# Attention probabilities in one packed tile: exponentials in two pieces, one block-diagonal global matmul, odd value tiles copied on chip

## The chip, the core and the metric

The kernel runs on one core of a Trainium2 chip. The metric is device time in microseconds of one execution; lower is better. The engines are named as in the profile: PE (matmul), PEld (its weight loads), DVE (vector), ACT (scalar, exponentials), POOL (general), SP (issues DMAs). They run side by side and meet at semaphores.

## The reference

```python
k_all = concat([k_g, k_l]);  v_all = concat([v_g, v_l])          # 32 global and 512 local tokens
out_g = softmax(scale * q_g @ k_all.T) @ v_all
s_ll  = where(|i - j| <= 32, scale * q_l @ k_l.T, -1e9)          # window of 32 to each side
s_lg  = scale * q_l @ k_g.T
out_l = softmax(concat([s_lg, s_ll])) @ concat([v_g, v_l])       # 4 batches, 8 heads, head_dim 64
x = concat([out_g, out_l]) as [2176 tokens, 512]
# soft mixture of experts: logits = x @ phi; softmax over tokens -> slot inputs,
# 8 experts with 4 slots each (relu(s @ w1[e]) @ w2[e]), softmax over slots -> x
# feed-forward: h = x @ w_in; (h - tanh(h)) @ w_out
```

All tensors are float32. The change touches the first part alone.

## The kernel before

The attention is cut into units. A batch has ten: eight local units, one for each head (units 0 to 3 and 5 to 8), and two global ones (4 and 9), in which four heads' global queries are computed together. Local tokens are handled in eight blocks of 64 queries. A block sees 128 local keys (64 and 32 to each side) and the 32 global keys, 160 columns in all. Blocks 2j and 2j+1 lie on the lower and upper 64 partitions of one tile, so a head's scores are a tile of 128 partitions by 4 groups of 160 columns, 640.

What a local unit does, engine by engine:

- PE, `scores` (L515): for two heads at once, 16 matmuls with K = 64 (the head dimension) into PSUM banks 0 to 3 (L534). For a global unit L525.
- DVE, `maxima` (L1031): adds the mask from PSUM into the tile `sc` (L1046), takes the maximum of each group of 160 into `mx` (L1051). There are four `sc` and four `mx`; the mask waits until the transposes of the head four before have read theirs (L1044).
- POOL, `lower` (L430): subtracts the maxima (L435).
- ACT, `probs` (L858): the exponential in place, one instruction of 640 elements (L866).
- PE, `turn_probs` (L538): four transposes of 128 columns (L544, L554) into bank 4, and two of 64 columns (L550), one for each half of the tile, into bank 5. They carry the probabilities of the global keys.
- ACT, `out_probs` (L868): copies both to the tile `eT`: 64x256 of bank 5 (L872), 128x512 of bank 4 (L874).
- PE, `weigh` (L557): two matmuls with the global values, K = 64 (rows 64), 130 columns each (L576), then eight of 64 queries by 65 columns with the value tiles (L585). A value tile has a column of ones, which gives the softmax's sum. Before the last two of them it takes the waits for the scores that it writes next: the banks must be free, that is, the mask of the unit before must be done (L508).
- DVE, `normalise` (L1054): reciprocal of the sum (L1058, L1060) and the product into x (L1068).

Blocks of even number start on a tile of 128 keys, odd ones in the middle. So the values lie in SBUF twice: five tiles `ve` from key 0, 128, ... and four tiles `vo` shifted by 64, both in `vv` and both loaded from HBM (L314, 1170 KB for four heads). The global values `vg` (L315, 130 KB) are laid out with zeros, so that one matmul of K = 64 serves the two groups of a half tile.

PE's order in slot k of a batch: turn unit k+1, weigh unit k, then the scores of a unit five ahead (in six of the ten slots). ACT in slot k: copies of unit k, exponential of unit k+2. DVE in slot k: normalise unit k, mask and maximum of unit k+5. POOL in slot k: lowers unit k+5, and behind slots 4 and 9 it issues four small DMAs each that spread the global rows into x (L425). Three passes run in a loop (batches 1 to 3), the fourth behind it. SP issues all loads in one queue, each behind a wait for the tile that it overwrites; the loads of expert weights are in the same queue (L335, L344 and on).

At the start PE runs dummy matmuls (`stay_awake`, L491), four of 512 columns before it waits for the constants, and one before each of the first three scores (L612).

Of the kernel before, what the change touches and what calls it, by code (L numbers as in the profile page):

```python
# [6 lines left out]
F32 = mybir.dt.float32  # L7
# [21 lines left out]
def constants(scale):  # L29

    c = np.zeros((P, C_END), np.float32)
    c[:, C_ID:C_ID + P] = np.eye(P)
    q = np.arange(P)[:, None] % 64

    a = np.concatenate([np.arange(128), np.full(32, -1)])[None, :]
    seen = (a < 0) | ((q <= a) & (a <= q + 2 * WINDOW))
    upper = np.arange(P)[:, None] >= 64
# [12 lines left out]
    c[:, C_ONE] = 1.0  # L50
    c[:, C_OWN:C_OWN + 2] = row[:, None] // 32 == np.arange(2)[None, :]
    return c


def program(nc, q_t, k_t, qg_t, v_t, vg_t, phi, w1, w2, w_in, w_out, const, out, small=SMALL):
# [15 lines left out]
    with ctx:  # L71
# [36 lines left out]
        vv = [place("vv0", [P, 4, 9, D + 1], F32)]  # L108
        vg = [place("vg0", [2 * SG, 4, 2, D + 1], F32)]
        early = at[0]  # L110
        vv.append(place("vv1", [P, 4, 9, D + 1], F32))
        vg.append(place("vg1", [2 * SG, 4, 2, D + 1], F32))
        ve = [v[:, :, 0:5] for v in vv]
        vo = [v[:, :, 5:9] for v in vv]
        sc = [place(f"sc{n}", [P, 640], F32) for n in range(4)]
        eT = [place(f"eT{n}", [P, 768], F32) for n in range(2)]
        scg = place("scg", [P, SL + SG], F32)
        mx = [place(f"mx{n}", [P, 4], F32) for n in range(4)]
# [107 lines left out]
        v_loaded = [sem(f"v_loaded{n}") for n in range(2)]  # L226
        scores_ready, masked_ready, max_ready, lowered_ready, gmax_ready, exp_ready, probsT_ready, probsT_copied, weighed_ready = (sem(n) for n in (
# [41 lines left out]
        def probs_of(k):  # L269
            return scg if k in GQ else sc[head_of(k)[2] % 4]  # L270
# [25 lines left out]
        def _(sp):  # L296
# [25 lines left out]
            global_queries(1)  # L322
            values(1, 0)
# [90 lines left out]
        def _(pool):  # L414
# [15 lines left out]
            def lower(i, k):  # L430

                e, m = probs_of(k), mx[head_of(k)[2] % 4]
# [52 lines left out]
        def _(pe):  # L485
# [9 lines left out]

            pe.wait_ge(zeros_ready, 1)
            stay_awake(4, 6, eT[0])
            pe.wait_ge(memsets_done, 1)
            pe.wait_ge(const_loaded, 16)
# [15 lines left out]
            def scores(k):  # L515
                bank = scores_ps(k)
                if k in GQ:

                    for part in range(2):
                        for j in range(4):  # L520
                            pr = 2 * (k // 5) + j // 2
                            r = slice(64 * (j % 2), 64 * (j % 2) + 64)
                            keys = kT[pr][r, 7, 64:64 + SG] if part else kT[pr][r, 0:8:2, 0:P]
# [14 lines left out]
            def turn_probs(i, k):  # L538

                e = probs_of(k)  # L540
                odd = 256 * (k % 2)
# [3 lines left out]
                if k in GQ:  # L545
                    pe.transpose(cols(5, P, odd)[0:SG, :], e[:, 512:544], ident).then_inc(gprobsT_ready, 1)
                    first = [P * c for c in range(4)]
                else:
                    for b in range(2):
                        mm = pe.transpose(cols(5, P, odd + P * b)[0:2 * SG, :], e[:, 320 * b + P:320 * b + P + 2 * SG], ident)  # L550
                    mm.then_inc(gprobsT_ready, 1)
                    first = [160 * j + SG * (j % 2) for j in range(4)]
                for c in range(1, 4):
                    mm = pe.transpose(cols(4, P, P * c), e[:, first[c]:first[c] + P], ident)  # L554
                mm.then_inc(probsT_ready, 1)

            def weigh(i, k, waits):  # L557
# [3 lines left out]
                pe.wait_ge(v_loaded[qd], 32 * i)  # L561
# [291 lines left out]
        def _(act):  # L853
# [4 lines left out]
            def probs(i, k):  # L858
# [159 lines left out]
        def _(dve):  # L1018
# [7 lines left out]
            nc.vector.memset(eT[1][:, 512:768], 0.0)  # L1026
# [4 lines left out]
            def maxima(i, k):  # L1031
# [10 lines left out]
                else:  # L1042

                    dve.wait_ge(probsT_ready, U * i + (unit_of(h - 4) if h >= 4 else unit_of(h + 4) - U) + 1)  # L1044
                    bank = scores_ps(k)
                    nc.vector.tensor_tensor(probs_of(k)[:].rearrange("p (b n) -> p b n", b=2),  # L1046
# [4 lines left out]
                    nc.vector.tensor_reduce(mx[h % 4][:], probs_of(k)[:].rearrange("p (j n) -> p j n", j=4),  # L1051
# [235 lines left out]
def attention_layout(q_l, k_l, v_l, q_g, k_g, v_g):  # L1287
# [9 lines left out]
    spans = [padded[..., 64 * t:64 * t + P] for t in range(8)]  # L1297
# [9 lines left out]
    tiles = [v[:, :, P * c:P * c + P] for c in range(5)] + [v[:, :, 64 + P * c:64 + P * c + P] for c in range(4)]  # L1307
    v_t = np.stack(tiles, axis=2).reshape(NB, 2, 4, 9, P, D + 1).transpose(0, 1, 4, 2, 3, 5).reshape(NB, 2, P, -1)
    own = np.zeros((NB, NH, 2, SG, 2, D + 1), np.float32)
    for b in range(2):  # L1310
        own[:, :, b, :, b] = with_one(v_g)
    vg_t = own.reshape(NB, 2, 4, 2 * SG, 2, D + 1).transpose(0, 1, 3, 2, 4, 5).reshape(NB, 2, 2 * SG, -1)
# [25 lines left out]
```

## Time and profile before

| | |
|---|---|
| median of 3 runs | 359.11 us (356.85 to 359.18) |
| profiled execution | 358.8 us |
| its span, first to last instruction | 357.0 us |
| mean granted TensorE clock | 0.974 |
| PE busy | 334.4 us (94%) |
| DVE busy | 205.7 us (58%) |
| ACT busy | 136.0 us (38%) |
| POOL busy | 77.9 us (22%) |
| HBM read | 68.08 MB |

The attention stage lasts from the start to about 127 us, the router to 152, the experts to 196, the feed-forward to the end. A pass of the attention loop takes 26.5 us. A busy share over the whole span is a mean over stages with different limits; the rows that follow are read stage by stage. The clock in the rows is the share of full speed that was granted to TensorE. Of an engine that waits for several semaphores the profile names the one that came last.

### The profile page before, as it was taken

How to read it: one execution, taken by the hardware profiler on the slowest of the kernel's cores; microseconds unless marked ns; L12 is line 12 of the kernel's file. 1: busy time of each engine (PE TensorE's matmuls, PEld its weight loads, DVE VectorE, ACT ScalarE, POOL GpSimd, SP SyncE). 2: the span in 40 equal slices, each digit the busy share in tenths (PEclk: the TensorE clock that was granted, in tenths of full speed). 3: DMA queues.
4: the chain of work that ended last, by engine and by line, in shares of the span. 5: the costliest groups of instructions: out<-in, count | busy, mean ns of one | idle time of the engine just before them, and what ended most of it. 6: DMA issues, size and time to landing. Idle time of an engine off the chain costs nothing.

```text
span 357.0 us, 8036 instructions
## 1 busy us (share of the span) xinstructions
PE 334.4 (94%) x3081; PEld 238.1 (67%) x3081; DVE 205.7 (58%) x424; ACT 136.0 (38%) x260; POOL 77.9 (22%) x88
## 2 busy tenths in 40 slices
PE   7599999999999999889988999999999999999991
PEld 3357877877877777323433258888888888888880
DVE  1448878788788355601140487566565656566660
ACT  1136556556556532110120555534324232432430
POOL 0224564554554300000000576600000000000000
PEclk9789999999999999999989899999999999999997
DMA  7994998988999994889999900003001100300202
GB/s 261 331 324 137 386 300 292 380 295 298 389 286 397 419 409 195 285 300 426 369 404 390 386 29 0 1 0 120 0 0 66 53 0 2 118 0 2 89 4 62
DMA packets 18452, 73.22 MB, mean 205 GB/s; under 512 B 2740, under 2 KB 3700, under 8 KB 14708
## 3 DMA queue, kind: packets, MB, share of 16 engines
q1 hardware_dynamic: 17380, 72.31, 54.7%
q8 instruction: 19, 0.31, 0.4%
q0 software_dynamic: 896, 0.23, 0.3%
q10 hardware_dynamic: 144, 0.26, 0.2%
q14 instruction: 13, 0.11, 0.1%
HBM read 68.08 MB, written 4.46 MB: 203 GB/s over the span
## 4 chain that ended last, share of the span: by engine, by line
PE 89%; DVE 5%; issue 3%; ACT 1%; DVEq 0%; ACTq 0%
PE ps L797 16%; PE ps L794 16%; PE ps L534 6%; PE ps L576 6%; PE ps L585 6%; PE ps L741 4%; PE ps L494 4%; PE ps L771 4%; PE ps L712 4%; PE ps L554 4%; PE ps L544 3%; PE ps L525 3%; PE ps L631 2%; PE ps L550 2%; PE ps L569 2%
## 5 line engine op out<-in xcount | busy, mean ns | idle before, releaser
L797 PE MATMUL ps<-wlo,gg 128*128 128x512 f32 x204 | 80.5, 395 | 0.0
L794 PE MATMUL ps<-whi,gg 128*128 128x512 f32 x204 | 80.2, 393 | 0.0
L1197 DVE SCALAR_TENSOR_TENSOR nt<-uu,ps 128x512 f32<-128x512 f32 (+2 forms) x80 | 48.5, 608 | 49.5 <-ACT uu L950 48.4
L950 ACT ACTIVATE uu<-ps 128x512 f32<-128x512 f32 (+2 forms) x80 | 42.8, 537 | 84.8 <-PE ps L771 81.2
L435 POOL TENSOR_TENSOR sc<-sc,mx 128x640 f32<-128x640 f32 x32 | 40.1, 1253 | 63.8 <-DVE mx L1051 63.8
L1208 DVE TENSOR_TENSOR gg<-nt,ps 128x512 fp32r<-128x512 f32 (+2 forms) x80 | 47.9, 600 | 0.1
L794 PEld LDWEIGHTS ps<-whi,gg 128*128 128x128 f32 x204 | 38.4, 188 | 8.8
L797 PEld LDWEIGHTS ps<-wlo,gg 128*128 128x128 f32 x204 | 38.3, 188 | 8.0
L1046 DVE TENSOR_TENSOR sc<-ps,cst 128x640 f32<-128x640 f32 x32 | 26.2, 820 | 14.3 <-PE ps L534 13.9
L872 ACT COPY eT<-ps 64x256 f32<-64x256 f32 (+1 forms) x40 | 13.8, 344 | 46.1 <-PE ps L550 33.2
L771 PE MATMUL ps<-cT,Pst 128*128 128x512 f32 (+2 forms) x80 | 29.0, 366 | 0.6 <-DVE gg L1208 0.5
L866 ACT ACTIVATE sc<-sc 128x640 f32<-128x640 f32 x32 | 23.7, 740 | 12.7 <-POOL sc L435 12.7
L794 PE MATMUL ps<-whi_first,gg 128*128 128x512 f32 x68 | 26.9, 395 | 0.4 <-DVE gg L1208 0.3
L1051 DVE TENSOR_REDUCE mx<-sc 128x4 f32<-128x640 f32 x32 | 26.2, 820 | 1.1
L797 PE MATMUL ps<-wlo_first,gg 128*128 128x512 f32 x68 | 26.7, 393 | 0.0
L874 ACT COPY eT<-ps 128x512 f32<-128x512 f32 x40 | 23.5, 587 | 0.6
L576 PE MATMUL ps<-vg,eT 64*128 64x130 f32 x128 | 22.7, 298 | 0.0
L585 PE MATMUL ps<-vv,eT 128*64 128x65 f32 x512 | 22.3, 229 | 0.0
L534 PE MATMUL ps<-kT,qT 64*64 64x160 f32 x512 | 22.2, 313 | 0.0
L576 PEld LDWEIGHTS ps<-vg,eT 64*128 64x128 f32 x128 | 16.6, 186 | 6.0 <-issue 4.7
L585 PEld LDWEIGHTS ps<-vv,eT 128*64 128x64 f32 x512 | 17.9, 137 | 3.9
L534 PEld LDWEIGHTS ps<-kT,qT 64*64 64x64 f32 x512 | 17.1, 138 | 2.7 <-issue 1.7
(115 smaller groups left out, 427.9 us busy)
## 6 DMA issues: line engine op xcount, KB each, us to landing
ring<-moe_w SPq DMA_DIRECT2D x6, 2048.0 KB, 10.1
kT<-k_t SPq DMA_DIRECT2D x16, 640.0 KB, 6.9
w<-moe_w SPq DMA_DIRECT2D x5, 2048.0 KB, 9.8
w<-moe_w SPq DMA_DIRECT2D x10, 1024.0 KB, 9.6
vv<-v_t SPq DMA_DIRECT2D x8, 1170.0 KB, 7.5
qT<-q_t SPq DMA_DIRECT2D x16, 256.0 KB, 5.0
win<-moe_w_in SPq DMA_DIRECT2D x4, 1024.0 KB, 17.2
wout<-moe_w_out SPq DMA_DIRECT2D x4, 1024.0 KB, 14.2
```

What stands on the lines that cost most here:

```text
L435: nc.gpsimd.tensor_tensor(by_j, by_j, m[:].unsqueeze(2).broadcast_to([P, 4, 160]), ALU.subtract).then_inc(lowered_ready, 1)
L534: mm = pe.matmul(o, qT[pr % 2][r, 64 * t:64 * t + 64], seen_keys(pr, t)[r], start=True, stop=True)
L576: pe.matmul(cols(6 + k % 2, 2 * (D + 1), 2 * (D + 1) * b), et[0:2 * SG, 512 + P * b:512 + P * b + P], vg[qd][0:2 * SG, h].rearrange("p j d ...
L585: mm = pe.matmul(ps[64 * a:64 * a + 64, 6 + k % 2, (D + 1) * j:(D + 1) * (j + 1)], et[:, P * j + 64 * a:P * j + 64 * a + 64], v, start=Fal ...
L771: pe.matmul(cols(h_bank(i, c), width), Pst[:, P * c:P * c + P], c_cols(i, width), start=True, stop=True).then_inc(h_ready, 1)
L794: pe.matmul(o, g, hi, start=(c == 0), stop=False)
L797: mm = pe.matmul(o, g, lo, start=False, stop=(c == NC - 1))
L950: nc.scalar.activation(uu[c % 2][:, 0:width], cols(h_bank(i, c), width), ACT.Square, scale=(1.0 / 3) ** 0.5).then_inc(square_ready, 1)
L1046: nc.vector.tensor_tensor(probs_of(k)[:].rearrange("p (b n) -> p b n", b=2), ps[:, bank:bank + 2, 0:320], cst[:, C_MASK:C_MASK + 640].rear ...
L1051: nc.vector.tensor_reduce(mx[h % 4][:], probs_of(k)[:].rearrange("p (j n) -> p j n", j=4), AX.X, ALU.max).then_inc(max_ready, 1)
L1197: nc.vector.scalar_tensor_tensor(out=nt[c % 2][:, 0:width], in0=uu[c % 2][:, 0:width], scalar=1.0, in1=cols(h_bank(i, c), width), op0=ALU. ...
L1208: nc.vector.tensor_tensor(gg[c % 4][:, 0:width], nt[c % 2][:, 0:width], cols(h_bank(i, c), width), ALU.add).then_inc(g_ready, 1)
```

## The change

- Exponentials and packing. ACT no longer works in place. It reads the lowered tile `sc` and writes a tile `pr` in another order: the 4 x 128 local columns together (one exponential of 512), then the global columns of all four groups together (one of 128). There are two `sc`, two `mx` and two `pr` instead of four `sc` and four `mx`. DVE's mask now waits for the exponential of the head two before.
- Global probabilities. The four groups' 32 global keys are one 128-column tile: one transpose instead of two, one copy of 128x128 instead of 64x256, and one matmul of K = 128 with 260 columns instead of two of K = 64 with 130. `vg` is now block-diagonal, 128 partitions by 4 heads by 4 blocks of 65. DVE clears it once at the start; per set of four heads four DMAs write the diagonal blocks (32 partitions, 4 pieces of 260 bytes on each). The first load of values waits for the clearing.
- Odd value tiles. Only the five even tiles are loaded. POOL copies the odd ones from them, rows 0 to 63 from the next tile and rows 64 to 127 from the same one, two copies of 64 x 4 x 4 x 65 for each set of four heads, the second behind a wait for the first. So that no partition has to change, the keys of odd blocks are rotated by 64 on the host, with the mask.
- The first pair of copies runs behind the lowering of unit 3, before anything is weighed; in the loop one pair runs in slot 2 behind the lowering of unit 7 and one in slot 8 behind that of unit 3 of the next batch.
- Start. PE runs two dummy matmuls, scores unit 0, two more, then unit 2 and unit 4 with a 32-column dummy in front of each; it waits for the constants only before the first transpose, which now stands before the scores of unit 4.

```diff
@@ constants
+    upper = np.arange(P)[:, None] >= 64
+    a = np.concatenate([np.where(upper, np.roll(np.arange(128), 64), np.arange(128)), np.full((P, 32), -1)], axis=1)
@@ tiles
-        vv = [place("vv0", [P, 4, 9, D + 1], F32)]
-        vg = [place("vg0", [2 * SG, 4, 2, D + 1], F32)]
+        ve = [place("ve0", [P, 4, 5, D + 1], F32)]
+        vo = [place("vo0", [P, 4, 4, D + 1], F32)]
+        vg = [place("vg0", [P, 4, 4, D + 1], F32)]
...
-        sc = [place(f"sc{n}", [P, 640], F32) for n in range(4)]
-        eT = [place(f"eT{n}", [P, 768], F32) for n in range(2)]
+        sc = [place(f"sc{n}", [P, 640], F32) for n in range(2)]
+        pr = [place(f"pr{n}", [P, 640], F32) for n in range(2)]
+        eT = [place(f"eT{n}", [P, 640], F32) for n in range(2)]
...
-        mx = [place(f"mx{n}", [P, 4], F32) for n in range(4)]
+        mx = [place(f"mx{n}", [P, 4], F32) for n in range(2)]
@@ SP
-                sp.dma_start(vv[qd][:].rearrange("p h c d -> p (h c d)"), v_t[i - 1, qd]).then_inc(v_loaded[qd], 16)
-                sp.dma_start(vg[qd][:].rearrange("p h j d -> p (h j d)"), vg_t[i - 1, qd]).then_inc(v_loaded[qd], 16)
+                sp.dma_start(ve[qd][:].rearrange("p h c d -> p (h c d)"), v_t[i - 1, qd]).then_inc(v_loaded[qd], 16)
+                for j in range(4):
+                    sp.dma_start(vg[qd][SG * j:SG * j + SG, :, j, :], vg_t[i - 1, qd]).then_inc(v_loaded[qd], 16)
...
+            sp.wait_ge(zeros_ready, 2)
             values(1, 0)
@@ POOL
+            def odd_values(i, qd, behind):
+                pool.wait_ge(lowered_ready, lowered(*behind))
+                pool.wait_ge(v_loaded[qd], 80 * i)
+                nc.gpsimd.tensor_copy(vo[qd][0:64], ve[qd][0:64, :, 1:5, :]).then_inc(odd_values_ready[qd], 1)
+                pool.wait_ge(odd_values_ready[qd], 2 * i - 1)
+                nc.gpsimd.tensor_copy(vo[qd][64:P], ve[qd][64:P, :, 0:4, :]).then_inc(odd_values_ready[qd], 1)
+                pool.wait_ge(odd_values_ready[qd], 2 * i)
...
+            odd_values(1, 0, (1, 3))
...
+                    if k == 2:
+                        odd_values(i, 1, (i, 7))
+                    if i < NB and k == 8:
+                        odd_values(i + 1, 0, (i + 1, 3))
@@ PE
-            stay_awake(4, 6, eT[0])
-            pe.wait_ge(memsets_done, 1)
-            pe.wait_ge(const_loaded, 16)
+            stay_awake(2, 6, eT[0])
...
-                    for b in range(2):
-                        mm = pe.transpose(cols(5, P, odd + P * b)[0:2 * SG, :], e[:, 320 * b + P:320 * b + P + 2 * SG], ident)
-                    mm.then_inc(gprobsT_ready, 1)
+                    pe.transpose(cols(5, P, odd), e[:, 512:640], ident).then_inc(gprobsT_ready, 1)
...
-                pe.wait_ge(v_loaded[qd], 32 * i)
+                pe.wait_ge(v_loaded[qd], 80 * i)
+                pe.wait_ge(odd_values_ready[qd], 2 * i)
...
-                    for b in range(2):
-                        pe.matmul(cols(6 + k % 2, 2 * (D + 1), 2 * (D + 1) * b), et[0:2 * SG, 512 + P * b:512 + P * b + P],
-                                  vg[qd][0:2 * SG, h].rearrange("p j d -> p (j d)"), start=(b == 0), stop=False,
-                                  skip_group_check=True)
+                    pe.matmul(cols(6 + k % 2, 4 * (D + 1)), et[:, 512:640], vg[qd][:, h].rearrange("p j d -> p (j d)"),
+                              start=True, stop=False, skip_group_check=True)
...
-            for u in (0, 2, 4):
-                wait_scores(1, u)
-                stay_awake(1, 7, eT[0])
-                scores(u)
+            wake_for_scores(1, 0, eT[0])
+            scores(0)
+            stay_awake(2, 6, eT[0])
+            wake_for_scores(1, 2, eT[0])
+            scores(2)
+            pe.wait_ge(const_loaded, 16)
             turn_probs(1, 0)
+            wake_for_scores(1, 4, cst)
+            scores(4)
@@ ACT
-                    nc.scalar.activation(e[:], e[:], ACT.Exp, scale=SCALE).then_inc(exp_ready, 1)
+                    act.wait_ge(probsT_ready, U * i + k - 1)
+                    low = sc[head_of(k)[1]]
+                    local = bass.AP(tensor=low[:].tensor, offset=low[:].offset, ap=[low[:].ap[0], [320, 2], [192, 2], [1, P]])
+                    both = low[:].rearrange("p (b n) -> p b n", b=2)[:, :, P:P + 2 * SG]
+                    nc.scalar.activation(e[:, 0:512].rearrange("p (b a n) -> p b a n", b=2, a=2), local, ACT.Exp, scale=SCALE)
+                    nc.scalar.activation(e[:, 512:640].rearrange("p (b n) -> p b n", b=2), both, ACT.Exp, scale=SCALE
+                                         ).then_inc(exp_ready, 1)
...
-                r, n = (SG, P) if k in GQ else (2 * SG, 2 * P)
-                nc.scalar.copy(eT[k % 2][0:r, 512:512 + n], cols(5, n, 256 * (k % 2))[0:r, :]).then_inc(gprobsT_copied, 1)
+                r = SG if k in GQ else P
+                nc.scalar.copy(eT[k % 2][0:r, 512:640], cols(5, P, P * (k % 2))[0:r, :]).then_inc(gprobsT_copied, 1)
@@ DVE
-            nc.vector.memset(eT[1][:, 512:768], 0.0)
+            nc.vector.memset(eT[1][:, 512:640], 0.0)
+            nc.vector.memset(vg[0][:], 0.0)
+            nc.vector.memset(vg[1][:], 0.0).then_inc(zeros_ready, 1)
...
-                    dve.wait_ge(probsT_ready, U * i + (unit_of(h - 4) if h >= 4 else unit_of(h + 4) - U) + 1)
+                    dve.wait_ge(exp_ready, U * i + (unit_of(h - 2) if h >= 2 else unit_of(h + 6) - U) + 1)
@@ attention_layout (host)
-    spans = [padded[..., 64 * t:64 * t + P] for t in range(8)]
+    spans = [np.roll(padded[..., 64 * t:64 * t + P], 64 * (t % 2), axis=3) for t in range(8)]
```

## Rows read from the trace of the kernel before

**Rows 1.** Busy time by stretches: us, then PE, PEld, DVE, ACT, POOL, PEclk, DMA share, GB/s.
```profile
61.10:87.70 26.60, 26.60 (x466) 20.99 (x469) 21.57 (x53) 15.47 (x31) 13.94 (x17) 1.00 0.92 321
...
114.20:127.60 13.40, 12.52 (x204) 8.84 (x204) 6.57 (x24) 6.09 (x13) 3.45 (x6) 1.00 1.01 420
```

**Rows 2.** Waits: engine, line, waited for, us in total, times, longest.
```profile
ACT sc L866 <- POOL sc L435: 12.7, 3, 11.6
...
PE ps L494 <- DVE sc L1046: 3.8, 2, 2.8
```

**Rows 3.** Chain that ended last: start us, us, what. Third pass, and its last part.
```profile
81.55 0.26 PE ps L544
81.81 0.22 PE ps L550 x2
...
82.36 0.64 PE ps L576 x4
83.00 0.67 PE ps L585 x16
...
122.82 0.86 PE ps L494 x2
```

**Rows 4.** Groups by line and form: count, busy us, mean ns, idle before.
```profile
L435 POOL TENSOR_TENSOR sc<-sc,mx 128x640 f32<-128x640 f32 x32 | 40.1, 1253 | 63.8 <-DVE mx L1051 63.8
...
L866 ACT ACTIVATE sc<-sc 128x640 f32<-128x640 f32 x32 | 23.7, 740 | 12.7 <-POOL sc L435 12.7
...
L872 ACT COPY eT<-ps 64x256 f32<-64x256 f32 x32 | 11.7, 366 | 33.2 <-PE ps L550 33.2
...
L872 ACT COPY eT<-ps 32x128 f32<-32x128 f32 x8 | 2.0, 255 | 12.9 <-PE ps L546 12.9
...
L465 POOL CAST whi_first<-wout 128x512 fp32r<-128x512 f32 x4 | 2.4, 611 | 46.4 <-DMA wout<-moe_w_out 46.4
```

**Rows 5.** Timeline of the loop, 75 to 85 us: start, us, engine, what.
```profile
75.32 0.33 SPq L314 DMA_DIRECT2D vv<-v_t  x1
...
77.46 1.98 POOL L425 DMA_DIRECT2D x<-xg  x4
...
81.30 1.25 POOL L435 TENSOR_TENSOR sc<-sc,mx 128x640 f32<-128x640 f32 x1 [1.87 <-DVE mx L1051]
...
82.46 0.81 DVE L1046 TENSOR_TENSOR sc<-ps,cst 128x640 f32<-128x640 f32 x1
...
82.88 0.74 ACT L866 ACTIVATE sc<-sc 128x640 f32<-128x640 f32 x1
...
84.96 0.82 DVE L1046 TENSOR_TENSOR sc<-ps,cst 128x640 f32<-128x640 f32 x1
```

**Rows 6.** DMA: queues (packets, MB, share of 16 engines), issues (KB, us to landing).
```profile
q0 software_dynamic: 896, 0.23, 0.3%
q10 hardware_dynamic: 144, 0.26, 0.2%
...
vv<-v_t SPq DMA_DIRECT2D x8, 1170.0 KB, 7.5
...
cst<-consts SPq DMA_DIRECT2D x1, 468.0 KB, 5.8
```

**Rows 7.** Timeline of the start, 0 to 24 us.
```profile
1.82 0.43 SPq L319 DMA_DIRECT2D cst<-consts  x1
...
9.28 1.32 PE L534 MATMUL ps<-kT,qT 64*64 64x160 f32 x32
...
10.82 0.82 DVE L1046 TENSOR_TENSOR sc<-ps,cst 128x640 f32<-128x640 f32 x1 [8.32 <-PE ps L534]
...
14.55 2.41 PE L534 MATMUL ps<-kT,qT 64*64 64x160 f32 x32
...
20.36 1.25 POOL L435 TENSOR_TENSOR sc<-sc,mx 128x640 f32<-128x640 f32 x1 [0.34 <-DVE mx L1051]
...
23.88 0.71 PE L576 MATMUL ps<-vg,eT 64*128 64x130 f32 x4
```

More of the change, by code:

```diff
@@ L33, in constants @@
     q = np.arange(P)[:, None] % 64
-    a = np.concatenate([np.arange(128), np.full(32, -1)])[None, :]
+    upper = np.arange(P)[:, None] >= 64
+    a = np.concatenate([np.where(upper, np.roll(np.arange(128), 64), np.arange(128)), np.full((P, 32), -1)], axis=1)
     seen = (a < 0) | ((q <= a) & (a <= q + 2 * WINDOW))
-    upper = np.arange(P)[:, None] >= 64
     first = seen & ~(~upper & (a >= 0) & (a < WINDOW))
@@ L107, in program @@
         qgT = place("qgT", [P, 4, SG], F32)
-        vv = [place("vv0", [P, 4, 9, D + 1], F32)]
-        vg = [place("vg0", [2 * SG, 4, 2, D + 1], F32)]
+        ve = [place("ve0", [P, 4, 5, D + 1], F32)]
+        vo = [place("vo0", [P, 4, 4, D + 1], F32)]
+        vg = [place("vg0", [P, 4, 4, D + 1], F32)]
         early = at[0]
[L111 to L114, printed above, removed]
-        sc = [place(f"sc{n}", [P, 640], F32) for n in range(4)]
-        eT = [place(f"eT{n}", [P, 768], F32) for n in range(2)]
+        ve.append(place("ve1", [P, 4, 5, D + 1], F32))
+        vo.append(place("vo1", [P, 4, 4, D + 1], F32))
+        vg.append(place("vg1", [P, 4, 4, D + 1], F32))
+        sc = [place(f"sc{n}", [P, 640], F32) for n in range(2)]
+        pr = [place(f"pr{n}", [P, 640], F32) for n in range(2)]
+        eT = [place(f"eT{n}", [P, 640], F32) for n in range(2)]
         scg = place("scg", [P, SL + SG], F32)
-        mx = [place(f"mx{n}", [P, 4], F32) for n in range(4)]
+        mx = [place(f"mx{n}", [P, 4], F32) for n in range(2)]
         gmx = place("gmx", [P, 2], F32)
@@ L226, in program @@
         v_loaded = [sem(f"v_loaded{n}") for n in range(2)]
+        odd_values_ready = [sem(f"odd_values_ready{n}") for n in range(2)]
         scores_ready, masked_ready, max_ready, lowered_ready, gmax_ready, exp_ready, probsT_ready, probsT_copied, weighed_ready = (sem(n) for n in (
@@ L269, in probs_of @@
         def probs_of(k):
-            return scg if k in GQ else sc[head_of(k)[2] % 4]
+            return scg if k in GQ else pr[k % 2]
         def lowered(i, k):
@@ L430, in lower @@
             def lower(i, k):
-                e, m = probs_of(k), mx[head_of(k)[2] % 4]
+                e, m = sc[head_of(k)[1]], mx[head_of(k)[1]]
                 pool.wait_ge(max_ready, NH * i + head_of(k)[2] + 1)
@@ L494, in stay_awake, with wake_for_scores @@
                     pe.matmul(cols(bank, 512), a[:, 0:P], a[:, 0:512], start=True, stop=True)
+            def wake_for_scores(i, u, a):
+                wait_scores(i, u)
+                pe.matmul(cols(7, 32), a[:, 0:P], a[:, 0:32], start=True, stop=True)
             pe.wait_ge(zeros_ready, 1)
-            stay_awake(4, 6, eT[0])
-            pe.wait_ge(memsets_done, 1)
-            pe.wait_ge(const_loaded, 16)
+            stay_awake(2, 6, eT[0])
             def wait_scores(i, k):
@@ L522, in scores @@
                             r = slice(64 * (j % 2), 64 * (j % 2) + 64)
-                            keys = kT[pr][r, 7, 64:64 + SG] if part else kT[pr][r, 0:8:2, 0:P]
+                            keys = kT[pr][r, 7, 0:SG] if part else kT[pr][r, 0:8:2, 0:P]
                             o = ps[32 * j:32 * j + 32, bank + part, 0:SG if part else 512]
@@ L540, in turn_probs @@
                 e = probs_of(k)
-                odd = 256 * (k % 2)
+                odd = P * (k % 2)
                 pe.wait_ge(exp_ready, U * i + k + 1)
@@ L546, in turn_probs @@
                     pe.transpose(cols(5, P, odd)[0:SG, :], e[:, 512:544], ident).then_inc(gprobsT_ready, 1)
-                    first = [P * c for c in range(4)]
                 else:
-                    for b in range(2):
-                        mm = pe.transpose(cols(5, P, odd + P * b)[0:2 * SG, :], e[:, 320 * b + P:320 * b + P + 2 * SG], ident)
-                    mm.then_inc(gprobsT_ready, 1)
-                    first = [160 * j + SG * (j % 2) for j in range(4)]
+                    pe.transpose(cols(5, P, odd), e[:, 512:640], ident).then_inc(gprobsT_ready, 1)
                 for c in range(1, 4):
-                    mm = pe.transpose(cols(4, P, P * c), e[:, first[c]:first[c] + P], ident)
+                    mm = pe.transpose(cols(4, P, P * c), e[:, P * c:P * c + P], ident)
                 mm.then_inc(probsT_ready, 1)
@@ L1042, in maxima @@
                 else:
-                    dve.wait_ge(probsT_ready, U * i + (unit_of(h - 4) if h >= 4 else unit_of(h + 4) - U) + 1)
+                    dve.wait_ge(exp_ready, U * i + (unit_of(h - 2) if h >= 2 else unit_of(h + 6) - U) + 1)
                     bank = scores_ps(k)
-                    nc.vector.tensor_tensor(probs_of(k)[:].rearrange("p (b n) -> p b n", b=2),
+                    nc.vector.tensor_tensor(sc[h % 2][:].rearrange("p (b n) -> p b n", b=2),
                                             ps[:, bank:bank + 2, 0:320],
@@ L1050, in maxima @@
                     dve.wait_ge(masked_ready, U * i + k + 1)
-                    nc.vector.tensor_reduce(mx[h % 4][:], probs_of(k)[:].rearrange("p (j n) -> p j n", j=4),
+                    nc.vector.tensor_reduce(mx[h % 2][:], sc[h % 2][:].rearrange("p (j n) -> p j n", j=4),
                                             AX.X, ALU.max).then_inc(max_ready, 1)
@@ L1306, in attention_layout @@
     v = np.concatenate([v, np.zeros((NB, NH, P, D + 1), np.float32)], axis=2)
[L1307 to L1312, printed above, removed]
+    tiles = [v[:, :, P * c:P * c + P] for c in range(5)]
+    v_t = np.stack(tiles, axis=2).reshape(NB, 2, 4, 5, P, D + 1).transpose(0, 1, 4, 2, 3, 5).reshape(NB, 2, P, -1)
+    vg_t = with_one(v_g).reshape(NB, 2, 4, SG, D + 1).transpose(0, 1, 3, 2, 4)
     qg_t = head_dims_first(q_g).transpose(0, 2, 1, 3)
```

## The prediction

> **What bounds the kernel now.** I read the busy time by stretches first. In one full pass of the attention loop (26.6 us long, ten units) PE is busy all of it and DVE 21.57 us, ACT 15.47, POOL 13.94; the DMA engines are 92% busy [rows 1]. In the last batch PE is busy 12.52 of 13.40 us. Then the waits: the attention stage has no wait of PE for another engine outside its first 20 us (the two waits of the fill, 3.8 us, are the largest), and ACT waits for POOL three times only, 12.7 us, nearly all before its first exponential [rows 2]. Then the chain of waits: inside the loop every piece of it is PE, one behind the other [rows 3]. So TensorE's stream sets the attention stage, at full granted clock (1.00 in that row, the 2.4 GHz level), and what comes off it shortens the span until DVE, POOL or the DMA engines take over. The later stages (router, experts, feed-forward) start from x and from DMAs that SP issues after semaphores of those same stages; the change touches none of their instructions.
>
> **PE's part.** A local unit now has two transposes for the global probabilities, 0.22 us on the chain, and two K=64 matmuls of 130 columns, four records, 0.64 us [rows 3]. After it there is one transpose (0.11) and one K=128 matmul of 260 columns. One transpose is half of the 0.22, so 0.11 goes. For the matmul the nearest row is the 512-column f32 matmul, two records in 0.86 us, which is 0.84 ns a column and record with nothing on top [rows 3]. 260 columns in two records are then 0.44 us, a saving of 0.20. The bound on the other side is from L576 itself: 0.16 us a record for 130 columns is 0.05 over that rate, and if each of the two new records keeps the 0.05 it takes 0.54, a saving of 0.10. I take 0.44, because a 512-column record carries no such excess and the excess looks like a weight load that 130 columns are too short to hide, which 217 ns are not. So 0.31 us (0.21 to 0.31) a unit, 32 local units: 9.9 us gross (6.7 to 9.9), 2.5 a pass. Global units don't change.
>
> **ACT.** An exponential of 640 elements takes 740 ns and the copy of 64x256 takes 366, that of 32x128 takes 255 [rows 4]: 0.87 ns an element, so about 0.19 us of an exponential are fixed. Two pieces cost 0.19 more (a little less, since neighbours overlap), the smaller copy gives back 0.11. Net at most +0.08 a unit, 0.6 us a pass on an engine with 11 us free: hidden behind PE, as long as the exponential is not late for DVE (below). The strided reads of the first piece have no row; nothing to the same 0.19 again is what I allow.
>
> **DVE.** Its instructions stay, but mask and maximum of a head now wait for the exponential of two heads before (two sc buffers) instead of a transpose of four heads before. The tight pairs are two units apart: the mask at 84.96 will need the exponential at 82.88, over at 83.62 [rows 5]: 1.3 us to spare, about 0.8 when the units are shorter and the exponential longer. DVE's 21.6 us of a pass stand against 24.1 then, 90%, so it is close to being the bound. One place shows it: PE must not write the next scores before the mask of the unit before is done. The mask at 82.46 ends at 83.27 [rows 5]; PE stands at that point about 1.9 us after the end of weighing at 81.55 [rows 3], at 83.5. With 0.11 and 0.20 gone it is there at 83.2 while the mask ends where it did relative to 81.55. That is some 0.1 to 0.2 us lost with the semaphore, twice a pass; I take 0.4 a pass for all such places.
>
> **POOL.** It gets four copies of 64 x 1040 elements a pass, in pairs, the second after a wait for the first: one pair behind the lowering of unit 7, one behind that of unit 3 of the next batch, the latter ahead of spreading the global rows (four DMA issues, 1.98 us [rows 5]). Queued behind the pairs are lowerings, and for those ACT waits, then DVE, then PE. The row for one input is the cast of 128x512, 611 ns [rows 4]; per element it gives 1.2 us a copy, fewer if part is fixed (1.1). The other bound is the two-input L435, 1253 ns for 640 elements [rows 4]: 2.0 us a copy. I take 1.2, as a copy has one input like the cast. A pair is 2.5 us with its waits. POOL is then busy 19 of 24 us. The lowering that used to start at 81.30 comes after a pair and the spreading: the spreading began at 77.46 [rows 5], so pair and spreading end at about 82.0, while the scores for that lowering are some 0.6 us earlier than before. It starts about 1.3 us late, the exponential at 82.88 had 0.3 to spare, so it is 1.0 late and DVE about 0.2. I charge 0.1 a pass for this. The waits for values sit in POOL's queue too: those values are issued at 75.32 [rows 5], the transfers took 7.5 us in the median [rows 6], and the pair that needs them starts near 88: hidden.
>
> The Trainium skill (GPSIMD Engine Reference, Performance versus the Vector engine) gives a body with one input about one cycle an element at 1.2 GHz, which would be an estimate of 0.9 us a copy. The row of the cast says 1.2, and the sum goes by the row.
>
> **DMA.** Odd tiles go: 4 of 9 parts of 1170 KB, twice a pass, 1.06 MB. At 321 GB/s for a share of 0.92 [rows 1] that is 3.0 us of every DMA engine, and the old vg another 0.8. Added are 1024 pieces of 260 bytes a pass, 64 for each engine. The nearest are POOL's 896 packets of 256 bytes, 0.3% of 16 spans, 19 ns each; the other bound is the 144 packets of 1.8 KB, 0.2%, 79 ns [rows 6]. So 1.2 to 5.1 us added; I take 20 to 30 ns, under 2. The engines' 24.5 us of a pass become 22.5 (21.9 to 25.8) against 24.6 of time: not the bound, nearly. SP issues three DMAs more for each set, 0.5 us each, and its next loads have units to spare.
>
> The Trainium skill (DMA: Bandwidth & Descriptors, Specifications) wants 512 bytes for line rate and says smaller ones are read, modified and written. Here the 256-byte packets took 19 ns, about 13 GB/s an engine against 22 in the loop, which agrees in direction; it is the ground of the second rival.
>
> **The fill.** Before, PE ran dummy matmuls up to its first scores at 9.28, and DVE masked them from 10.82; the constants, issued at 1.82 [rows 7], took 5.8 us [rows 6] and were there at 7.6. Now PE doesn't wait for the constants and has two dummies fewer in front. DVE can mask from about 8.3 instead: 2.0 to 2.8 gained. The second scores came after another dummy and took 2.41 us [rows 7] where the first took 1.32; now the dummies run while DVE masks, which gives 1 to 2 more. Unit 3 was lowered at 21.6 (20.36 + 1.25); now at about 17.5 (16.3 to 18.5). But then comes the first pair of POOL copies, 2.5, and weighing waits for it: it starts at about 20.5 (19 to 21.2) rather than 23.88 [rows 7]. PE has stood nearly idle for 5 us by then, and the rows say what that does: the scores after an idle stretch took 1.8 times as long. I take off 1 us: 2.5 gained (1 to 4.5).
>
> **The sum.** Fill 2.5; three passes at 2.5 - 0.5 = 2.0 make 6.0; last batch 2.5 - 0.5 = 2.0. Together 10.5 off 357.0: 346.5. The profiled execution took 358.8, 1.8 more than its span, so 348.3; the median of the runs shown is 359.11, 0.3 above that execution, so 348.5.
>
> **The rivals.**
> - *POOL's copies are slow* (slower). At 2.0 us a copy a pair is 4.1 to 4.2. The lowering due at 81.30 starts 3 us late, its exponential and the mask of two heads on come 1.8 late; the other pair, behind unit 7, delays unit 8 by over 3 us, past the turn that PE has for it. Per pass I get 24.1 + 4 to 5, about 28.6 against 26.5, 7 us in 3.5 passes, with the fill gaining only 0.5 to 1: 365. It decides from about 1.6 us a copy on, where the pass is as long as before. For it: POOL's two-input rate, and the odd shape. Against it: the cast. Chance 0.13.
> - *The DMA engines become the bound.* At 79 ns a piece the pass is 25.8 instead of 24.6, so 4 us come back: 352. Chance 0.12.
> - *No difference*: copies near 1.6 us, or the gain of PE at 0.21 a unit and DVE, at 90%, giving up the rest, with no gain in the fill. 6.7 gross less 3.5 of waits: 356 to 360. Chance 0.14.
> - *The fill gives all of its 4.5 and the waits are nil*: 344.5. Chance 0.10.
>
> **How the numbers follow.** My forecast, 348.5, has 0.51 and covers 345.5 to 351. The range from 344 to 359 takes the fast case, the DMA rival and the better part of no difference. A measurement of this kernel can tell about 1% (3.6 us) from no change. Faster by over 1% (below 355.5): 0.51 + 0.12 + 0.10, and a small part of no difference, 0.75. Within 1%: 0.12. Slower: 0.13.
>
> **What would show it.** PE's chain pieces for the vg matmul at 0.44 us and one transpose at 0.11; a pass of 24.6 us; POOL copies of 1.2 us; PE waiting for a mask once or twice a pass by 0.1 to 0.2 us; a DMA share below 0.95 in the loop; weighing beginning at about 20.5 us. I am wrong if PE waits for exponentials or ACT for lowerings in every pass, or if the stages behind the attention grow by what it loses.

## The result: slower, and the profile after

| | before | changed kernel |
|---|---|---|
| median | 358.51 us (4 runs, 356.85 to 359.18) | 365.61 us (4 runs, 363.49 to 367.39) |
| span of the profiled execution | 357.0 us | 362.1 us |
| last global row of the attention written | 127.16 us | 135.25 us |

The ratio is 1.022, with a 95% interval of 1.015 to 1.029. Forecast were 348.5 us and a range from 344 to 359.

The first place to look is the pass of the attention loop. The columns are those of [rows 1]: stretch, its length, busy time of PE, PEld, DVE, ACT, POOL, granted clock, DMA share, GB/s. The changed kernel:

```profile
64.30:94.90 30.60, 26.66 (x434) 19.42 (x435) 21.43 (x53) 16.12 (x38) 18.07 (x21) 0.94 0.72 246
```

A pass takes 30.6 us where it took 26.6 [rows 1] and 24.6 were forecast. PE is no longer busy throughout, and its granted clock was 0.94 on average, where it was 1.00. So the time went to standing still, and some of it to matmuls at the lower clock level. DVE's work is the same, the DMA engines have less to do (0.72). Who stood waiting for whom, from the list of waits of the changed kernel (engine and line, waited for, us in total, times, longest):

```profile
ACT pr L889 <- POOL sc L439: 16.3, 14, 8.7
PE ps L592 <- POOL vo L447: 15.6, 8, 3.8
...
DVE xg L1092 <- POOLq L472: 6.9, 2, 3.5
...
DVE xg L1092 <- POOLq L467: 2.7, 3, 1.0
```

[rows 2] had no PE wait of this kind. L592 is the block-diagonal matmul, the first of `weigh`; L447 is the second copy of a pair. Eight waits are all eight pairs, 15.6 us, 3.77 of them before the very first weighing. The two rows below them are new as well: DVE, about to write the global row of unit 4 or 9 into `xg`, waits for POOL's sequencer. The chain that ended last runs through the copies (start us, us, what):

```profile
60.54 1.26 POOL sc L439
61.81 0.05 issue
61.86 1.05 POOL vo L445
62.91 0.05 issue
62.96 1.06 POOL vo L447
64.03 0.28 issue
64.30 0.68 PE ps L592 x2
```

In [rows 3] all of it was PE. Why the loss comes back in every pass shows further along the same chain:

```profile
70.72 1.32 PE ps L554 x32
72.04 0.82 DVE sc L1073
72.88 0.83 DVE mx L1078
...
73.78 1.26 POOL sc L439
75.03 1.30 issue
...
76.37 1.26 POOL sc L439
```

PE writes the scores of units 2 and 3 of the batch to come at 70.72. From there the path through mask, maximum, two lowerings and the pair reaches `weigh` of unit 0 at 79.90, 9.2 us later (in the 1.30 us POOL waits for the maximum of unit 3). PE's own work from 70.72 on is done at 76.88, after 6.2 us. The path starts from PE's own scores, so it is as long again in the next pass, and PE catches up on nothing.

And this is the place before unit 0 in the timeline (start us, us, engine, what, in brackets the idle time before and who ended it), the third batch about to be weighed:

```profile
76.37 1.25 POOL L439 TENSOR_TENSOR sc<-sc,mx 128x640 f32<-128x640 f32 x1 [1.34 <-DVE mx L1078]
...
77.69 1.04 POOL L445 COPY vo<-ve 64x1040 f32<-64x1040 f32 x1
...
78.79 1.05 POOL L447 COPY vo<-ve 64x1040 f32<-64x1040 f32 x1
...
79.90 0.71 PE L592 MATMUL ps<-vg,eT 128*128 128x260 f32 x2 [3.02 <-POOL vo L447]
80.03 0.28 DVE L1092 TENSOR_SCALAR xg<-ps,rden 128x64 f32<-128x64 f32 x1 [3.47 <-POOLq L472]
...
81.48 2.41 PE L554 MATMUL ps<-kT,qT 64*64 64x160 f32 x32
```

POOL lowers unit 3 of the batch to come, then makes the pair. PE has finished its work at 76.88 and has nothing else that it may do before `weigh` of unit 0; it stands for 3.02 us. DVE stands beside it for 3.47. The scores behind take 2.41 us, where 1.32 is usual [rows 7]. The granted clock of that stretch (0.52, last but two) says why: it is the lower of the two levels, 1.2 GHz, where the stretch of `weigh` ahead of it still had 1.00.

```profile
79.90:81.10 1.20, 1.20 (x14) 0.72 (x14) 1.03 (x4) 0.00 (x0) 0.28 (x1) 1.00 0.89 175
81.10:84.00 2.90, 2.89 (x38) 2.22 (x38) 0.91 (x4) 0.00 (x0) 1.70 (x4) 0.52 0.93 363
```

The changed kernel's groups have the parts that the sum was made of (count, busy us, mean ns, idle before):

```profile
L592 PE MATMUL ps<-vg,eT 128*128 128x260 f32 x64 | 20.0, 394 | 15.6 <-POOL vo L447 15.6
...
L889 ACT ACTIVATE pr<-sc 128x512 f32<-128x512 f32 x32 | 20.2, 631 | 16.6 <-POOL sc L439 16.3
...
L890 ACT ACTIVATE pr<-sc 128x128 f32<-128x128 f32 x32 | 9.5, 296 | 0.0
...
L447 POOL COPY vo<-ve 64x1040 f32<-64x1040 f32 x8 | 8.4, 1052 | 0.5
L445 POOL COPY vo<-ve 64x1040 f32<-64x1040 f32 x8 | 8.3, 1043 | 0.5
```

### The profile page after: what moved, and what is told of

It reads as the page before. It is cut to its first block, busy times and chain, and to the rows that moved or that the text cites. A ratio compares the mean times of both kernels' runs of the same rounds, so it can differ in the third digit from the quotient of the medians.

```text
span 362.1 us, 8011 instructions
## 1 busy us (share of the span) xinstructions
PE 326.1 (90%) x2985; PEld 230.2 (64%) x2985; DVE 207.0 (57%) x426; ACT 138.1 (38%) x292; POOL 94.7 (26%) x104
## 4 chain that ended last, share of the span: by engine, by line
PE 67%; DVE 11%; POOL 10%; issue 6%; DMA 2%; ACT 1%; DVEq 0%; SPq 0%; POOLq 0%; PEldq 0%
PE ps L816 16%; PE ps L813 16%; POOL sc L439 6%; PE ps L554 5%; PE ps L790 4%; PE ps L760 4%; PE ps L731 4%; DVE sc L1073 4%; PE ps L600 3%; DVE mx L1078 3%; PE ps L592 2%; POOL vo L447 2%; POOL vo L445 2%; PE ps L650 2%; DMA cst<-consts 2%
## 5 line engine op out<-in xcount | busy, mean ns | idle before, releaser
L592 PE MATMUL ps<-vg,eT 128*128 128x260 f32 x64 | 20.0, 394 | 15.6 <-POOL vo L447 15.6
L897 ACT COPY eT<-ps 128x128 f32<-128x128 f32 (+1 forms) x40 | 10.5, 262 | 46.1 <-PE ps L568 33.9
L600 PEld LDWEIGHTS ps<-ve,eT 128*64 128x64 f32 x256 | 18.6, 140 | 12.9 <-issue 11.1
L889 ACT ACTIVATE pr<-sc 128x512 f32<-128x512 f32 x32 | 20.2, 631 | 16.6 <-POOL sc L439 16.3
L554 PE MATMUL ps<-kT,qT 64*64 64x160 f32 x512 | 25.5, 346 | 0.0
L600 PE MATMUL ps<-ve,eT 128*64 128x65 f32 x256 | 24.4, 234 | 1.0
L600 PE MATMUL ps<-vo,eT 128*64 128x65 f32 x256 | 24.5, 234 | 0.0
L592 PEld LDWEIGHTS ps<-vg,eT 128*128 128x128 f32 x64 | 9.7, 190 | 17.8 <-POOL vo L447 10.5
```

Source lines behind the costliest of these rows:

```text
L554: mm = pe.matmul(o, qT[pr % 2][r, 64 * t:64 * t + 64], seen_keys(pr, t)[r], start=True, stop=True)
L592: pe.matmul(cols(6 + k % 2, 4 * (D + 1)), et[:, 512:640], vg[qd][:, h].rearrange("p j d -> p (j d)"), start=True, stop=False, skip_group_c ...
L600: mm = pe.matmul(ps[64 * a:64 * a + 64, 6 + k % 2, (D + 1) * j:(D + 1) * (j + 1)], et[:, P * j + 64 * a:P * j + 64 * a + 64], v, start=Fal ...
```

## The experiments

Half passes below are the times from one global row's write into `xg` (DVE) to the next, five units apart; two make a pass. Before they were 13.26 us, in the changed kernel 15.85 and 14.8 by turns (15.85 ends at unit 9, whose slot contains the wait before unit 0). The theories: **W**, PE waits for the pair itself. **R**, POOL's release of `xg` stands behind the pair; DVE waits for it, behind DVE the mask of unit 4, and for that mask PE. **Q**, the lowerings behind the pairs come late; this is the prediction's. **L**, the masks wait for exponentials two heads before. **D**, the small pieces load the DMA engines.

In brackets behind each title stand the median, the ratio to the kernel before and that ratio's 95% interval. The cuts of code are shortened (`...`).

**Odd tiles from HBM, no copies** (349.6 us, ratio to before 0.982, 0.975 to 0.989)

```diff
-                sp.dma_start(ve[qd]..., v_t[i - 1, qd]).then_inc(v_loaded[qd], 16)      # 5 tiles
+                sp.dma_start(vv[qd]..., v_t[i - 1, qd]).then_inc(v_loaded[qd], 16)      # 9 tiles
...
-            odd_values(1, 0, (1, 3))
...
-                    if k == 2:
-                        odd_values(i, 1, (i, 7))
-                    if i < NB and k == 8:
-                        odd_values(i + 1, 0, (i + 1, 3))
...
-                pe.wait_ge(odd_values_ready[qd], 2 * i)
```

> The changed kernel, but the odd value tiles come from HBM again (nine tiles in one load, the odd ones rotated on the host as the keys are); POOL copies nothing and PE waits for no copy. Packed exponentials, the block-diagonal matmul, two sc buffers, the small vg pieces and the new start all stay. Theory W (PE waits for the pair of copies, which stands behind the lowering of unit 3 or 7) and theory Q (POOL's copies hold up lowerings behind them) both say: a pass of 24.5 to 25 us instead of 30.5, first weighing at about 17 us, the whole about 345. Theory L (the masks wait for exponentials two heads before) and theory D (260-byte pieces load the DMA engines) say: the pass stays above 28 and the whole above 357.

Half passes of 12.4 us, but for one of 13.97 in the first batches; a pass of 24.8. The first weighing came at 15.60, yet the second not before 21.55: PE waited 2.7 us for the queries of the next heads. The 13.97 has a cause of its own: before that weighing PE waited 1.37 us for the small pieces of vg, once. These two waits are about what the whole is above the expected 345. L and D are out as causes of the loss: both are still in this kernel, the two buffers and the small pieces, no mask waits for an exponential, and behind its first batches it runs at the pace that PE's sum gives. The whole loss comes with the copies.

**The copies aside** (359.7 us, 1.004, 0.999 to 1.010)

```diff
-                nc.gpsimd.tensor_copy(vo[qd][0:64], ve[qd][0:64, :, 1:5, :])...
+                nc.gpsimd.tensor_copy(vx[0:64], ve[qd][0:64, :, 1:5, :])...             # a spare tile
...
-                nc.gpsimd.tensor_copy(vo[qd][64:P], ve[qd][64:P, :, 0:4, :])...
+                nc.gpsimd.tensor_copy(vx[64:P], ve[qd][64:P, :, 0:4, :])...
...
-                pe.wait_ge(odd_values_ready[qd], 2 * i)
```

> As the run before it, odd tiles from HBM, but POOL also makes its pairs of copies at the same places of its queue, into a spare tile that nobody reads. So POOL is as busy as in the changed kernel and PE waits for no copy. Theory W: within 2 us of the run without copies, about 346 to 348, a pass of 25. Theory Q: the lowerings behind the pairs come as late as in the changed kernel, and most of the loss is there, 355 or more.

10 us above the run without copies, which is Q's number and not W's. PE waits for nothing of the pair here, and still the half passes are 15.87 and 14.79. So W alone does not carry the loss. But the way is not Q's either. The timeline at the same place of this kernel:

```profile
73.84 1.05 POOL L450 COPY vx<-vv 64x1040 f32<-64x1040 f32 x1
75.08 0.28 DVE L1094 TENSOR_SCALAR xg<-ps,rden 128x64 f32<-128x64 f32 x1 [3.48 <-POOLq L475]
75.37 0.72 DVE L1066 CUSTOM_DVE_ANT_0 scg<-ps,cst 128x544 f32<-128x544 f32 x1
```

and its waits:

```profile
PE ps L602 <- DVE gmx L1066: 8.1, 4, 3.4
DVE xg L1094 <- POOLq L475: 7.0, 2, 3.5
```

L475 is the line in POOL's program that raises `xg_free`. It has no work of its own; it stands in slot 8 behind the pair. DVE cannot write the global row of unit 9, so it cannot mask unit 4 of the next batch (L1066), so PE cannot write the next scores and stops in the middle of `weigh`. At this place PE stood for 3.30 us. That is R, formed here, and the next two runs were made for it.

**The copies aside, and the release first** (347.1 us, 0.977, 0.970 to 0.985)

```diff
-                    if i > 1 and k == 3:
+                    if i > 1 and k == 0:
                         pool.wait_ge(xg_spread[0], 64 * (i - 1))
                         pool.sem_inc(xg_free[0], 1)
...
-                    if i > 1 and k == 8:
+                    if i > 1 and k == 6:
                         pool.wait_ge(xg_spread[1], 64 * (i - 1))
                         pool.sem_inc(xg_free[1], 1)
```

> As the run with the copies aside (odd tiles from HBM, POOL copies into a spare tile), but POOL frees the tiles xg of the global rows (it waits for their spreading DMAs of the batch before and raises xg_free) in slots 0 and 6 instead of slots 3 and 8, so ahead of the pairs. Theory R (what the copies hold up in POOL's queue is the release of xg, for which DVE waits before the row of unit 9 or 4, and behind it the mask for which PE waits): the half passes fall from 14.8 and 15.9 us to 12.4 to 13, the whole to 347 to 350, level with the run without copies. Theory Q (the held-up lowerings themselves): it stays within 2 us of the copies-aside run's 359.7.

Two semaphore increments moved, and about 12 us are gone. Half passes 12.39 to 12.92. POOL is as busy as in the changed kernel, PE works without a gap and at full granted clock (columns as in [rows 1]):

```profile
55.60:80.40 24.80, 24.52 (x436) 18.22 (x435) 21.45 (x52) 16.23 (x38) 18.11 (x21) 1.00 0.97 344
```

Q is out: the lowerings are held up here as before (ACT waited for them 17 times, 19.1 us in all; 14 times, 16.3 us in the changed kernel), and nothing comes of it.

**The release first, alone** (366.6 us, 1.029, 1.022 to 1.037)

The same edit on the changed kernel.

> The changed kernel with only that release of xg moved ahead of the pairs. The wait of PE for the pair (theory W) stays. If W and R are two waits of about the same length side by side at the same place (3.0 and 3.5 us in the changed kernel), taking one away leaves the other: half passes of 15 to 15.5 instead of 15.9, the whole 359 to 363. If R alone carried the loss: near 350.

No gain, where 359 to 363 us and half passes of 15 to 15.5 were expected; the half passes are 17.2 and 13.2, so a pass is 30.4 instead of 30.6. PE's wait for the pair is unchanged (15.6 us in eight waits), and DVE waits for no release any more. The four kernels make a square:

| | release behind the pair | release first |
|---|---|---|
| PE waits for the pair | 365.6 (the change) | 366.6 |
| PE doesn't | 359.7 | 347.1 |

W and R are two waits side by side, over the same 3 us. From 347.1, W alone costs 19.5 us, R alone 12.6, both together 18.5: each is enough to lose the time, and only without both is it gained. The lower row also differs in where the odd tiles come from; the runs below, which copy them on chip and reach the same 347 to 350 us, show that this isn't the reason.

**Dummy matmuls in the wait** (360.9 us, 1.012, 1.007 to 1.018)

```diff
                 pe.wait_ge(x_ready, U * i + k - 1)
+                if k in (0, 5):
+                    for _ in range(6 if k == 0 else 1):
+                        pe.matmul(cols(6 + k % 2, 256), cst[:, 0:P], cst[:, 0:256], start=True, stop=True)
```

> The changed kernel with dummy matmuls of 256 columns where PE would stand still before units 0 (six, 2.6 us) and 5 (one, 0.4 us) of each batch. The wait for the pair is the same. If the fall of the granted clock after the wait costs something by itself (scores of 2.41 us where 1.32 is usual): one pass shorter by 1 to 1.5 us, the whole 3 to 5 us less. If it is hidden behind DVE and POOL: within 1.5 us of the changed kernel.

The copies and the waits for them stay, but PE is kept working through most of them. The granted clock is back:

```profile
60.90:90.00 29.10, 28.34 (x449) 20.78 (x449) 21.45 (x52) 16.25 (x39) 18.16 (x21) 1.00 0.74 258
```

A pass is 29.1 instead of 30.6. The half pass that contains the wait is as long as before (15.86); the one behind it fell from 14.8 to 13.2. So of the 5.8 us by which the changed kernel's pass exceeds 24.8, about 1.5 are matmuls at the lower clock level after PE had stood still. Of the other 4.3, 3.7 are PE's two waits (3.02 before unit 0, 0.66 before unit 5). What the last 0.6 are isn't shown; waits of DVE and PE behind these two are the likely ones.

**The pairs one slot earlier** (350.3 us, 0.981, 0.976 to 0.986)

```diff
-            for k in range(4):
+            for k in range(3):
                 lower(1, k)
-            odd_values(1, 0, (1, 3))
+            odd_values(1, 0, (1, 2))
+            lower(1, 3)
...
-                    if k == 2:
-                        odd_values(i, 1, (i, 7))
-                    if i < NB and k == 8:
-                        odd_values(i + 1, 0, (i + 1, 3))
+                    if k == 1:
+                        odd_values(i, 1, (i, 6))
+                    if i < NB and k == 7:
+                        odd_values(i + 1, 0, (i + 1, 2))
```

> The changed kernel with both pairs of copies one slot earlier in POOL's queue, behind the lowerings of units 6 and 2 (at the start too), nothing else. POOL's work is the same. Theory W: the wait of PE before unit 0 falls from 3.0 us to 1 or less and the one before unit 5 goes, with them the half-speed scores after them; a pass of 26 to 27, the whole 350 to 354. Theory Q: the same work in the same queue, within 2 us of the changed kernel.

Half passes 12.4 to 13.6. The same work on the same queue, 15 us less. This edit takes away most of W (PE waited for pairs four times, 4.5 us, instead of 15.6) and most of R too (DVE's waits for the release are 2.0 us instead of 9.6).

**The pairs earlier and the release first** (348.5 us, 0.979, 0.970 to 0.987)

> The changed kernel with the pairs one slot earlier (as tried before: 350.3) and the release of xg ahead of them. By W and R together nothing of the pairs should be left on PE's path: half passes of 12.4 to 12.8 throughout instead of 12.4 to 13.6, the whole 346 to 349. If POOL's lowerings are held up (Q): no change against 350.3.

That is no clear step from 350.3. Every second half pass is 13.3 still, where 12.4 to 12.8 were expected: PE waited 0.72 to 0.94 us for the pair before unit 0 of three batches. POOL had waited 0.4 to 0.6 us for the small pieces of vg before those pairs, as both loads share one semaphore.

**A semaphore for the even tiles alone** (348.6 us, 0.979, 0.974 to 0.984)

```diff
-                    sp.dma_start(vg[qd][...], vg_t[i - 1, qd]).then_inc(v_loaded[qd], 16)
+                    sp.dma_start(vg[qd][...], vg_t[i - 1, qd]).then_inc(vg_loaded[qd], 16)
...
-                pool.wait_ge(v_loaded[qd], 80 * i)
+                pool.wait_ge(v_loaded[qd], 16 * i)
...
-                pe.wait_ge(v_loaded[qd], 80 * i)
+                pe.wait_ge(v_loaded[qd], 16 * i)
+                pe.wait_ge(vg_loaded[qd], 64 * i)
```

> The changed kernel with the pairs a slot earlier and the release of xg ahead of them (348.5 before), and with separate semaphores for the even tiles and for the small vg pieces, so that the pair waits for the even tiles alone. In the run without this POOL still waited 0.4 to 0.6 us for vg before a pair, and PE 1.0 us before unit 0 of three batches. If that is the whole remainder: half passes of 12.4 to 12.9 and 346 to 347.5. If the wait for the lowering of unit 2 is what is left: no change.

13.02 instead of 13.3 in those half passes, 1 us over the loop, which the total does not show (346 to 347.5 was expected). What is left above 12.4, 0.6 us, is still W: PE waited 0.43 to 0.63 us for the pair before unit 0 of three batches.

**The first pair behind unit 1 as well** (347.0 us, 0.972, 0.968 to 0.977)

```diff
-            for k in range(3):
+            for k in range(2):
                 lower(1, k)
-            odd_values(1, 0, (1, 2))
-            lower(1, 3)
+            odd_values(1, 0, (1, 1))
+            for k in range(2, 4):
+                lower(1, k)
```

> As the run before it, with the very first pair behind the lowering of unit 1 instead of unit 2, where POOL stands idle for the maximum of unit 2. The first weighing comes 1 to 1.8 us earlier, at about 17 us; 1 us less in all, 345 to 346.5, if the queries of the second pair of heads are there by then, else no change.

The first weighing came at 15.88 instead of 17.71. The whole is 347.0, the lowest of the kernels whose odd tiles are copied on chip, though not clearly below the 348.6 of the run before, and 9.7 us below the kernel before in the runs beside it (356.7). That the copies as such gain anything over loading the tiles is not shown: the interval of this run meets that of the copies aside with the release first (0.970 to 0.985), which loads all of them. PE's waits for copies have shrunk to this, from 15.6:

```profile
PE ps L596 <- POOL vo L448: 1.5, 3, 0.6
```

**The start alone** (352.5 us, 0.988, 0.984 to 0.992), the kernel before with PE's new start:

> The kernel before with only the new start of PE (two dummies instead of four, no wait for the constants ahead of the scores, the first transpose ahead of the scores of unit 4). It has no copies to wait for. By the changed kernel's trace (unit 3 lowered at 16.9 instead of 21.6) the first weighing should come 4.5 to 7 us earlier and the whole be 351 to 354. If the loads of the second pair of heads, or the clock after an idle stretch, eat it: 355 to 358.

The first weighing came at 15.46 instead of 23.88 [rows 7], 8.4 us earlier (4.5 to 7 were expected), the second at 22.57 instead of 27.19, 4.6 earlier, and that is what is left at the end. Between them PE stood 2.0 us for the queries of the next heads and then made scores in 2.41 us.

**The packing alone** (352.5 us, 0.986, 0.981 to 0.991), odd tiles from HBM, no copies, the old start:

> The run with the odd tiles from HBM and no copies, but with the start of the kernel before. What is left of the change is the packing: exponentials in two pieces, one transpose and one matmul for the global part, two sc buffers, small vg pieces. By the prediction's sum for PE, 0.31 us a local unit less the waits: half passes of 12.4 us and 6 to 8 us off the kernel before, about 350 to 352. If the packing gives less than its own sum: 353 or more.

Half passes of 12.39, two of them 13.2 (PE waited once 0.62 us for the small pieces of vg and once 0.77 for DVE); the first weighing came at 24.5, 0.6 later than before. It is 4.2 us in the total, where 6 to 8 were expected. The start gives 4.5 us and the packing 4.2, together 8.7, against 7.8 for both in the first experiment.

## Why the prediction was wrong

By its own steps:

- **PE's part: right for a unit.** The new matmul takes 0.44 us on the chain (54.32 and 84.95 in the changed kernel), the transpose 0.11. Where nothing is in the way a pass is 24.8 us; the text said 24.6. In the total the packing alone gave 4.2 us, of 8.0 in the sum.
- **ACT: right.** 631 and 296 ns, 0.93 us together as forecast, and hidden; in the changed kernel no mask waited for an exponential.
- **DVE: right in kind.** It didn't become the bound at 21.5 of 24.8 us.
- **The size of a copy: nearly.** 1.05 us against 1.2. The estimate from the Trainium skill (GPSIMD Engine Reference, Performance versus the Vector engine) was 0.9; the measurement lies midway between them.
- **DMA: right as to the bound.** A share of 0.72 of 30.6 us is 22.0 us of work, 22.5 were forecast, and PE waited for none of it in the loop of the changed kernel. One term was off: SP needs 2.5 to 3.0 us to issue the four small DMAs where 0.5 each was assumed. Nothing waited for that in the changed kernel's loop, though in several experiments PE or POOL waited for these pieces, at most 1.6 us at a time.
- **The fill: right in kind, its gain too low.** Weighing began at 19.14 instead of about 20.5, which is 4.7 us gained and not 2.5; 3.8 of them were left at the first global row (46.19 against 49.96). What held it was the pair, 16.93 to 19.1.
- **POOL: this step failed.** The text put it so: "Queued behind the pairs are lowerings, and for those ACT waits, then DVE, then PE." It followed what stands behind the pair in POOL's queue and charged 0.1 us a pass. The pass came out at 30.6 us, 5.8 above the 24.8 that the same work takes when neither wait is there. One of its signs of being wrong, ACT waiting for lowerings in every pass, did come true, but the run with the release first shows that this cost nothing. Two things were left out, and both were in the diff and the code.

First, who waits for the pair itself. `weigh` got a new wait, `odd_values_ready`, before units 0 and 5, and it was priced for the fill only, never in the loop. The trace of before has the numbers, the lowering of unit 3 and PE's first matmuls of unit 0:

```profile
76.26 1.25 POOL L435 TENSOR_TENSOR sc<-sc,mx 128x640 f32<-128x640 f32 x1 [1.46 <-DVE mx L1051]
...
76.92 0.71 PE L576 MATMUL ps<-vg,eT 64*128 64x130 f32 x4
```

The lowering ended at 77.5; a pair of 2.5 us ends at 80.0; weighing of unit 0 began at 76.92. The pair stood there to be 3 us late, on PE. The changed kernel shows 3.02.

Second, the semaphore increment behind the pair. The text does not name `xg_free`, which is neither an instruction with a duration nor a DMA. DVE waits for it one slot later, 3.47 us at the place shown.

The rival that ended on the slower side had the wrong mechanism. It made POOL's copies the culprit from 1.6 us each on, by way of the late lowerings. They took 1.05 us and did no harm by that way; that its 365 us is what was measured is luck. By the rows just shown even copies of 0.5 us in the same place would end at about 78.6, an estimate, and be 1.7 us late.

How 8.1 us in the attention stage come about (135.25 against 127.16): the first weighing came 4.7 us earlier (19.14 against 23.88), the three passes from there to the last batch took 91.6 instead of 79.6 us (to 110.72 and 103.43), +12.0, and the last batch, which has the wait before unit 5 as well, +0.8. The profiled execution has 3.0 us less behind the attention stage (226.9 from the last global row to the end, 229.8 before), though nothing of the change lies there. Two groups of matmuls there took less time: 595 ns each instead of 688 in the second expert layer (1.7 us), 600 instead of 779 in the product with `win` (1.3 us). The mean granted clock of the experts' 44 us was 0.95 in the trace of before and 1.00 in this one. As the runs of one kernel spread over 3 to 4 us, this most likely belongs to the spread and not to the change.

## What to carry to other kernels

When work is moved onto another engine, price it at every place where someone waits for it, not only for what stands behind it in the queue: take from the trace when the producer can end, when the consumer would have started, and subtract. Then read the queue behind it again for semaphore increments that have no duration, since they release others. And when two waits cover the same gap, removing either one can show nothing or little; test them together before ruling out either.

## What the runs showed of the hardware

- A stop of PE costs more than its length. After 3 us without work the next scores took 2.41 us instead of 1.32 at a granted clock of 0.52, and the loop's mean was 0.94; with dummy matmuls in the same gap it was 1.00 and a pass was 1.5 us shorter. The length of the stop alone does not decide it: in the start alone the scores took 2.41 us after a stop of 2.0, in the run without copies 1.32 after one of 2.7.
- A DMA of 128 pieces of 260 bytes occupies SP's queue for 0.62 to 0.76 us, more than the load of `ve`, 650 KB in 128 pieces (0.33 to 0.43). The changed kernel's timeline has the four of a set in one row:

```profile
65.31 2.64 SPq L318 DMA_DIRECT2D vg<-vg_t  x4
```
- A plain copy on POOL of 64 x 1040 f32 takes 1.05 us, 1.0 ns an element, where the cast in [rows 4] takes 1.2.
